# First layer of a two-layer network on FFT data: difference and sum kept in PSUM for the activation

**Profile.** One profiled execution on the slowest core, in us unless ns is written; L12 is line 12 of the kernel. 1 busy time (PEld: TensorE's weight loads), 2 busy tenths in 40 slices (PEclk: granted clock), 3 DMA queues, 4 the chain that ended last, 5 costly groups with the idle time before them and its releaser, 6 DMA issues.

```text
span 1007.1 us, 12318 instructions
## 1 busy us (share of the span) xinstructions
PE 976.6 (97%) x4172; PEld 783.6 (78%) x4172; DVE 643.2 (64%) x957; ACT 437.2 (43%) x713; POOL 366.4 (36%) x300
## 2 busy tenths in 40 slices
PE   7699899999999999999999999999999999999998
PEld 3357667788888888888888888888888888888886
DVE  4789999974348974438975338975347984443433
ACT  3346666662216662216662125662225652222211
POOL 4659999850005850004860004760004770000000
PEclk9899999999999999999999999999999999999999
DMA  9653121000001000001000001000001000001001
GB/s 270 165 185 115 53 63 42 1 11 1 1 1 63 0 11 0 0 0 61 0 10 0 0 0 61 0 10 0 0 0 41 0 0 1 1 1 41 1 1 41
DMA packets 17848, 31.47 MB, mean 31 GB/s; under 512 B 3760, under 2 KB 13865, under 8 KB 17062
## 3 DMA queue, kind: packets, MB, share of 16 engines
q1 hardware_dynamic: 17816, 31.07, 10.2%
HBM read 21.79 MB, written 9.26 MB: 31 GB/s over the span
## 4 chain that ended last, share of the span: by engine, by line
PE 81%; POOL 1%; DVE 0%; ACT 0%; issue 0%; ACTq 0%
PE PS L415 27%; PE PS L416 27%; PE PS L417 27%; POOL g_lo L874 0%; DVE h L798 0%; POOL x_lo L235 0%; ACT neg L608 0%; DVE stage L768 0%; ACT g_hi L613 0%; ACT wo_hi L221 0%; ACT x_hi L581 0%; ACTq L612 0%; DVE a_sb L782 0%
## 5 line engine op out<-in xcount | busy, mean ns | idle before, releaser
L874 POOL TENSOR_TENSOR g_lo<-h,g_hi 128x502 fp32r<-128x502 f32 x192 | 257.5, 1362 | 430.0 <-ACT g_hi L613 430.0
L415 PE MATMUL PS<-g_lo,wo_hi 128*128 128x502 f32 x768 | 301.4, 393 | 11.1 <-POOL g_lo L874 7.6
L416 PE MATMUL PS<-g_hi,wo_lo 128*128 128x502 f32 x768 | 299.4, 390 | 0.0
L417 PE MATMUL PS<-g_hi,wo_hi 128*128 128x502 f32 x768 | 298.6, 389 | 0.0
L620 ACT ACTIVATE h<-PS 128x502 f32<-128x502 f32 x192 | 113.0, 591 | 354.7 <-PE PS L417 354.6
L806 DVE CAST g_hi<-h 128x502 fp32r<-128x502 f32 x192 | 80.5, 419 | 281.2 <-PE PS L417 278.6
L798 DVE SCALAR_TENSOR_TENSOR h<-neg,sign,h 128x502 f32<-128x502 f32 x192 | 191.3, 1036 | 26.6 <-ACT neg L608 26.6
L415 PEld LDWEIGHTS PS<-g_lo,wo_hi 128*128 128x128 f32 x768 | 144.4, 188 | 50.8 <-POOL g_lo L874 11.9
L417 PEld LDWEIGHTS PS<-g_hi,wo_hi 128*128 128x128 f32 x768 | 144.6, 188 | 30.0
L416 PEld LDWEIGHTS PS<-g_hi,wo_lo 128*128 128x128 f32 x768 | 144.6, 188 | 29.0
L608 ACT ACTIVATE neg<-h,slope 128x502 f32<-128x502 f32 x192 | 126.8, 708 | 68.6 <-DVE h L790 68.6
(11 more groups left out here) (84 smaller groups left out, 740.5 us busy)
## 6 DMA issues: line engine op xcount, KB each, us to landing
out_dram<-stage SPq DMA_DIRECT2D x12, 502.0 KB, 3.3
xin<-xfold_dram SPq DMA_DIRECT2D x4, 1032.0 KB, 14.8
stage<-w_out_dram SPq DMA_DIRECT2D x16, 256.0 KB, 3.1
uv_scratch<-uv_out SPq DMA_DIRECT2D x4, 753.0 KB, 6.1
uv<-uv_scratch SPq DMA_DIRECT2D x6, 502.0 KB, 4.0
w_raw<-w_in_dram SPq DMA_DIRECT2D x8, 256.0 KB, 7.3
stage<-w_in_dram SPq DMA_DIRECT2D x8, 256.0 KB, 2.9
xin<-xfold_dram SPq DMA_DIRECT2D x2, 975.6 KB
```

What stands on the lines that cost most here:

```text
L415: nc.tensor.matmul(dst, a_hi, b_lo, start=first, stop=False)
L416: nc.tensor.matmul(dst, a_lo, b_hi, start=False, stop=False)
L417: last = nc.tensor.matmul(dst, a_hi, b_hi, start=False, stop=final)
L874: nc.gpsimd.tensor_tensor(g_lo[:, i, s, :], h[:, i, s, :], g_hi[:, i, s, :].bitcast(F32), ALU.subtract).then_inc(lo1_done, 1)
```

**Timings so far.**

- time, median of 3 runs: 1005.72 us (1005.07 to 1006.09)
- profiled execution, first to last instruction: span 1007.1 us (the profile has no other time of it)
- TensorE busy (PE): 976.6 us, 97%
- VectorE busy (DVE): 643.2 us, 64%
- ScalarE busy (ACT): 437.2 us, 43%
- GpSimd busy (POOL): 366.4 us, 36%
- line 798, VectorE, x192: 1036 ns each
- line 790, VectorE, x192: 675 ns each
- line 608, ScalarE, x192: 708 ns each
- line 874, GpSimd, x192: 1362 ns each

**Computes.**

```python
def _attn_ref(x):                      # x: (2, 3008, 256) f32
    X = np.fft.fft(x, axis=1)
    X = np.fft.fft(X, axis=2)
    return X.real.astype(np.float32)

def _moe_ref(x, w_in, w_out, alpha):   # first layer, 6016 tokens, 256 -> 2048 -> 256
    h = x @ w_in
    g = np.maximum(h, 0.0) + alpha * np.minimum(h, 0.0)
    return (g @ w_out).astype(np.float32)

def _moe2_ref(x, w_in, w_out):         # second layer, 256 -> 2048 -> 256
    h = x @ w_in
    g = h * (1.0 / (1.0 + np.exp(-h)))
    return (g @ w_out).astype(np.float32)

# reference: _attn_ref, then _moe_ref, then _moe2_ref
```

**Modification.** The difference and the sum are written to the two PSUM banks that held the products, not to h. ScalarE's Relu (line 608) and VectorE's joining operation (line 798) read them there, and h receives only the joined result. The sum overwrites a bank that the difference still reads, so a wait on h_done stands between them. The wait for the reader of h's slot moves from line 790 to line 798. TensorE may refill the banks only when the joining operation has read them: its wait goes from h_done to g_done.

```diff
@@ first_product (TensorE)
-                    pe.wait_ge(h_done if was[0] == 1 else silu_done, halves(was[1], was[2], 1))
+                    pe.wait_ge(g_done if was[0] == 1 else silu_done, halves(was[1], was[2], 1))
@@ phase (ScalarE)
-                            nc.scalar.activation(neg[:, s, :], h[:, i, s, :], ACT.Relu, scale=slope[:, f:f + 1]
+                            nc.scalar.activation(neg[:, s, :], PS[:, 4 + 2 * i + s, 0:CW], ACT.Relu, scale=slope[:, f:f + 1]
                                                  ).then_inc(neg_done, 1)
@@ phase (VectorE)
                         for s, op in enumerate((ALU.subtract, ALU.add)):
-                            if was:
-
-                                dve.wait_ge(lo1_done if was[0] == 1 else lo2_done, halves(was[1], was[2], s))
-                            nc.vector.tensor_tensor(h[:, i, s, :], a_sb[:, :], PS[:, set_ + 1, 0:CW], op
+                            if s == 1:
+                                dve.wait_ge(h_done, halves(c, f, 0))
+                            nc.vector.tensor_tensor(PS[:, set_ + s, 0:CW], a_sb[:, :], PS[:, set_ + 1, 0:CW], op
                                                     ).then_inc(h_done, 1)
...
                         for s in range(2):
                             dve.wait_ge(neg_done, halves(c, f, s))
+                            if was:
+                                dve.wait_ge(lo1_done if was[0] == 1 else lo2_done, halves(was[1], was[2], s))
                             nc.vector.scalar_tensor_tensor(h[:, i, s, :], neg[:, s, :], sign[:, f:f + 1],
-                                                           h[:, i, s, :], ALU.mult, ALU.add).then_inc(g_done, 1)
+                                                           PS[:, set_ + s, 0:CW], ALU.mult, ALU.add).then_inc(g_done, 1)
```

**Forecast.** TensorE was taken to bound most of the kernel, GpSimd the first two chunks; 22 steps at 0.57 us save 12.5 us, later chunks nothing, giving 993.5 us, 8 times in 10 between 989.0 and 1000.0.

**Outcome.** Run time went down by 1.4%.

The kernel after takes 991.75 us (median of 4 runs, 990.46 to 993.12), the kernel before 1005.41 us on the same chip (1005.07 to 1006.09, 4 runs). The ratio is 0.9855, with a 95% interval of 0.984 to 0.987: 13.7 us less.

A forecast was written before the change was run, and what follows sets the result against it.

The forecast's parts named there:

- GpSimd having no pause in a step of 4.64 us: First two chunks: two g_lo (2.94 us) and one weight piece (1.77) fill the step, 0.57 us above TensorE's 4.07.
- two joins take 1.46 us: Line 798 with one source in PSUM should match line 782's 0.73 us each, instead of 2.43 us for two.
- GpSimd's step was to be 3.75 us: First two chunks: GpSimd's step after regaining time on g_lo and the weight piece, under TensorE's 4.07 us.
- the 0.5 us that the piece would get back: GpSimd's weight piece, 1.77 us before: estimated saving by the same share as g_lo, which regains 0.43 us.
- the sum over steps: Weight pieces fall on 22 steps (16 in first chunk, 6 in second), 0.57 us each: 12.5 us saved.
- The way to the other side: Line 798 stays at 2.43 us, TensorE's refill waits 0.6 us in 22 steps: about 1019 us; chance of slower 0.06.

**Why the prediction was right.**

The forecast was 993.5 us, 989.0 to 1000.0; 991.75 us were measured against 1005.41 us before, a ratio of 0.9855 (0.984 to 0.987).

**The main cause.** VectorE's joining operation read two sources from SBUF (neg and h), and so it and GpSimd's operations kept each other waiting, some 0.9 us for GpSimd in each ordinary step of the first two chunks; with the second source in PSUM both run at their own length, the two joins of a step in 1.46 us instead of 2.43. Moving that source alone (and the wait that must go with it), with difference and sum still in SBUF and ScalarE still reading them there, took 990.97 us against 1007.19. With all of the change kept and only that source in SBUF the kernel took 1006.47 us against 1007.19, which the interval of the ratio (0.9984 to 1.0006) does not tell from no change. So PSUM as the place of the results, ScalarE's read there and the moved wait for h's slot are worth nothing in time by themselves.

**How they kept each other waiting** is seen in a step of the kernel before, in its timeline of the first chunk:

```profile
93.52 1.27 POOL L874 TENSOR_TENSOR g_lo<-h,g_hi 128x502 fp32r<-128x502 f32 x1
...
95.47 0.62 ACT L613 ACTIVATE g_hi<-h 128x502 fp32r<-128x502 f32 x1 [0.27 <-DVE h L798]
96.48 1.71 POOL L874 TENSOR_TENSOR g_lo<-h,g_hi 128x502 fp32r<-128x502 f32 x1
...
97.09 0.62 ACT L613 ACTIVATE g_hi<-h 128x502 fp32r<-128x502 f32 x1 [1.00 <-DVE h L798]
```

ScalarE's g_hi starts when a join is done. The joins began at 94.63, GpSimd's weight piece is recorded from 94.75 on. The first join released ScalarE at 95.47, the second only at 97.09, half a microsecond after GpSimd's piece ended at 96.52 (94.75 + 1.77). So the second join ran behind the piece, the piece behind the first join (1.77 us, against 1.31 after the change), and the first g_lo behind the second join (1.71 us, against 1.27 for the one with no join beside it). That is taking turns by whole operations, not sharing. The end of the joins follows the end of the piece: with GpSimd's piece cut to half of its columns the second join ended at 93.27, again 0.54 us after the piece (92.73), as here (97.06 and 96.52); in the kernel after it ends before the piece (90.50 and 90.87).

That the operation with two SBUF sources is not slow by itself is seen in a later chunk of the kernel before, where GpSimd waited for work from 498.39 us on, 0.23 us after the first of these joins began:

```profile
498.16 1.41 DVE L798 SCALAR_TENSOR_TENSOR h<-neg,sign,h 128x502 f32<-128x502 f32 x2 [0.20 <-ACT neg L608]
```

Two joins took 1.41 us there, no more than the 1.46 us of two with one source in PSUM after the change.

The Trainium skill, in "SBUF — State Buffer", section "Who interferes with whom", states the condition: a VectorE instruction with two SBUF inputs contends with a GpSimd instruction that reads SBUF, and one with at most one SBUF input, outside the modes that use two ports, does not. The traces agree with both: 1148 ns for a join from two SBUF sources among GpSimd's work, 734 for one from SBUF and PSUM.

**GpSimd with its waits set the pace of the first two chunks, and TensorE that of all the rest.** The forecast took this from GpSimd having no pause in a step of 4.64 us while TensorE's 18 matmuls need 4.07. It held: from the first product of the first chunk to the start of the second layer the program went from 146.0 to 130.1 us, and from there to the end from 794.9 to 795.0. Neither engine's own work would have been too long: in the kernel after GpSimd's step is 3.72 us from start to start and VectorE's 3.64, both under TensorE's 4.07. GpSimd's two waits, 1.77 - 1.31 = 0.46 us in the piece and 1.71 - 1.27 = 0.44 in g_lo, make up nearly all of the difference to 4.64. Halving GpSimd's work on the weight pieces brought the step to 4.08 us and the kernel to 996.36 us; taking 0.27 us per step from VectorE elsewhere left the step at 4.60 and the kernel at 1004.85, because the two joins grew from 2.43 to 2.66 us.

**The sizes.** The forecast let two joins take 1.46 us, and they take 1.46; GpSimd's step was to be 3.75 us and is 3.72 (its records add up to 2.52 + 1.31 = 3.83, but overlap by some hundredths). The forecast called the 0.5 us that the piece would get back the same share as g_lo's; that share (0.43 of 2.94) would be 0.26 us. The piece got 0.46 back, since it waits for one join, as a pair of g_lo does: the size was right, its reason was not. The term that was mis-sized is the sum over steps: 22 steps with weight pieces, 0.57 us each, 12.5 us. By TensorE's starts in the profiles only 17 steps were ordinary slow ones; they went from 4.65 to 4.11 us on average and gave 9.2 us. But the two chunks gave 15.9 us in the profiles, so the forecast gain (12.2 us) came near the measured one (13.7) by some luck: 0.57 us for each of 22 steps was a little too much for the ordinary ones, and steps that gave far more were not seen. Two single steps gave 4.0 us; in the kernel before TensorE's starts there read:

```profile
115.07 0.39 PE L415 MATMUL PS<-x_lo,G_hi 128*128 128x502 f32 x1
...
118.20 0.49 PE L415 MATMUL PS<-g_lo,wo_hi 128*128 128x502 f32 x1 [1.61 <-POOL g_lo L874]
...
121.03 0.39 PE L415 MATMUL PS<-x_lo,G_hi 128*128 128x502 f32 x1
...
148.83 0.39 PE L415 MATMUL PS<-uv_lo,G_hi 128*128 128x502 f32 x1
...
152.17 0.47 PE L415 MATMUL PS<-g_lo,wo_hi 128*128 128x502 f32 x1 [1.82 <-DVE x L766]
...
155.04 0.39 PE L415 MATMUL PS<-uv_lo,G_hi 128*128 128x502 f32 x1
```

The step in which VectorE also splits the next chunk's data took 121.03 - 115.07 = 5.96 us, the one in which the first chunk's result is copied out 155.04 - 148.83 = 6.21 us. After the change every step of these chunks from 88 us on takes 4.08 to 4.13 us, so these two gave 1.9 and 2.1 us. With GpSimd and VectorE ahead of TensorE, such extra work has slack to fall into. The splitting of the next chunk's data shows it. It still reads two SBUF sources, and after the change it took 3.05 us in the first chunk, beside GpSimd, where in the later chunks it takes 1.20; TensorE's steps there took 4.10 to 4.13 us all the same.

Of the remaining 2.7 us, 2.4 lie in the last steps of the second chunk, in four of which GpSimd also splits a part of x (1.72 us each before, 1.29 after); that was not tested alone.

**The way to the other side** was that the joins stay slow and TensorE's refill, which now waits for them, costs 0.6 us more in each of 22 steps, 1019 us in all. The kernel with everything but the source tried just that: TensorE did pause for the joins (47 times, 26.3 us, where it paused 35 times, 19.4 us, for g_lo in the kernel before), but the time stayed at 1006.47 us. GpSimd waited for work as little as before (14.1 us between 60 and 225 us, 14.2 before), and TensorE's step stayed at 4.63 us: the pause for the joins took the place of the one for g_lo, and was not added to it.

The timed gain, 13.7 us, is smaller than the profiled one, 17.1, so the profiled shares above may be too large in all by some 3 us; with runs of the kernel before between 1005.07 and 1010.78 us on two chips, that difference is not explained further.

**What to carry to other kernels.**

Where VectorE and GpSimd are both full in a step, look whether their operations are longer than the same form is elsewhere in the trace: 1.77 us for an untouched operation, against 1.29 for the same one elsewhere in the kernel before and 1.31 after the change, showed a wait that no list of waits names. Then take one SBUF source off the VectorE operation that lies beside GpSimd's work; a result that can stay in PSUM does it without a copy. What that is worth is set by the steps in which GpSimd paces TensorE, here two of twelve phases (six chunks, two layers each), and not by the 52 us that the joins got shorter over the whole program (191.3 to 139.0 us). A shorter operation elsewhere on the waiting engine mostly becomes a longer wait: the joins grew from 2.43 to 2.66 us when VectorE's operation ahead of them was halved.

**What the runs showed of the hardware.**

Two sources from the same SBUF tile count as two: the join of neg with neg took 1148 ns on average in the first two chunks, much like the join of neg with h (1179). And a wait of this kind stands in the profile as the length of an instruction, with no idle time before it: GpSimd, full at 4.64 us per step, did 3.72 us of work. The difference and sum written to PSUM took 686 ns instead of 675, and ScalarE's Relu read from PSUM 682 instead of 708.
